# Probability-times-value products spread over every step, and one ScalarE order for odd and even steps

### Which function is being tuned?

```python
q, k, v: (4, 8, 1152, 64);  w_in: (512, 2048);  w_out: (2048, 512);  alpha: (2048,)
q_pool = q.reshape(B, H, S // 2, 2, D).mean(axis=3)            # 576 queries a head
scores = scale * q_pool @ k.T                                  # 576 x 1152
attn = exp(scores - max) ; attn = attn / (attn.sum(-1) + 1e-09)
x = (attn @ v) -> (2304, 512)
h = x @ w_in ; g = max(h, 0) + alpha * min(h, 0) ; out = g @ w_out
```

### What does the change do?

The nine key blocks of a group are spread over four or five consecutive steps, even and odd, and begin with the ninth block (number 8), which now starts the sum; block 7 ends it. Both parities of a pair share one table. The group 0 scale stands in tile 1 for both parities and the group 1 scale in tile 6; the last group 0 scale comes after the step loop. In odd steps ScalarE does the end exponential before its copy, as it does in even steps.

```diff
-    PRODUCT = [{1: (1, 1, (0, 1, 2)), 3: (1, 1, (3, 4, 5)), 5: (1, 1, (6, 7, 8)), 7: (0, 0, (0, 1, 2, 3, 4))},
-               {0: (0, 1, (5, 6, 7, 8)), 2: (1, 1, (0, 1, 2, 3, 4)), 4: (1, 1, (5, 6, 7, 8)),
-                6: (0, 0, (0, 1, 2, 3, 4)), 8: (0, 0, (5, 6, 7, 8))}]
+    PRODUCT = {6: (0, (8, 0)), 7: (0, (1, 2)), 8: (0, (3, 4)), 0: (0, (5, 6, 7)),
+               1: (1, (8, 0)), 2: (1, (1, 2)), 3: (1, (3, 4)), 4: (1, (5, 6)), 5: (1, (7,))}
     INVERT = {5: 0, 0: 1}
-    SCALE = [{0: 0, 6: 1}, {1: 0, 5: 1}]
+    SCALE = {1: 0, 6: 1}
...
             def step(s, pair, left=2):                       # ScalarE
                 t, g = s % TILES, s // TILES % 2
-                if left > 0 and s % 2 == 0:
-                    exponential_cut(s + 1, exp_cut_done)
+                if left > 0:
+                    exponential_cut(s + 1, exp_cut_done if s % 2 == 0 else even_cut_done)
                 if s > 0:
                     act.wait_ge(tr_ready[0], 1).then_inc(tr_ready[0], -1)
                     nc.scalar.activation(pt_half((s - 1) % TILES, 0), half_columns(slot_ps[0][:, :]),
                                          ACT.Copy).then_inc(slot_free[0], 1)
-                if left > 0 and s % 2 == 1:
-
-                    exponential_cut(s + 1, even_cut_done)
                 if left > 0:
                     exponential(s + 1)
...
-                if t in SCALE[g] and pair is not None:       # VectorE
-                    scale(SCALE[g][t], pair + (0 if s < 2 * TILES else 1))
-                    if SCALE[g][t] == 1:
+                if t in SCALE and pair is not None:
+                    scale(SCALE[t], pair + (0 if s < 2 * TILES else 1))
+                    if SCALE[t] == 1:
...
             dve.wait_ge(alpha_in, 16).then_inc(alpha_in, -16)
+            scale(0, NPAIR - 1)
...
                 for a in tiles:                              # TensorE, product
-                    if a == 0:
+                    first = a == KT - 1
+                    if first:
                         pe.wait_ge(pv_free, 1).then_inc(pv_free, -1)
...
-                        cols = pt_last if a == KT - 1 else pt[:, a, :]
+                        cols = pt_last if first else pt[:, a, :]
                         ins = nc.tensor.matmul(pv_ps[h * D:(h + 1) * D, 0:n], v_f[2 * g + h][:, a, :],
-                                               cols[:, at:at + n], start=(a == 0), stop=(a == KT - 1))
-                        if a == KT - 1:
+                                               cols[:, at:at + n], start=first, stop=(a == KT - 2))
+                        if a == KT - 2:
                             ins.then_inc(pv_done, 1)
...
-                if t in PRODUCT[g]:
-                    group, back, tiles = PRODUCT[g][t]
-                    if back == 0:
-                        product(group, g, tiles)
-                    elif pair is not None:
-                        product(group, 1 - g, tiles)
+                group, tiles = PRODUCT[t]
+                if t > 5:
+                    product(group, g, tiles)
+                elif pair is not None:
+                    product(group, 1 - g, tiles)
...
-            product(1, 1, range(KT))                         # after the last step
+            product(1, 1, (KT - 1,) + tuple(range(KT - 1)))
```

### What did one profiled run look like?

One profiled execution on the slowest core, in us unless ns is written; L12 is line 12 of the kernel. 1 busy time (PEld: TensorE's weight loads), 2 busy tenths in 40 slices (PEclk: granted clock), 3 DMA queues, 4 the chain that ended last, 5 costly groups with the idle time before them and its releaser, 6 DMA issues. The chain is left out here.

```text
span 897.7 us, 20876 instructions
## 1 busy us (share of the span) xinstructions
PE 846.3 (94%) x6897; PEld 653.1 (73%) x6897; DVE 517.0 (58%) x792; ACT 424.8 (47%) x939; POOL 406.7 (45%) x320
## 2 busy tenths in 40 slices
PE   2899999999999999999999999999999999999996
PEld 1566666666665656666566899998999998999995
DVE  3677677776777777777774443445444445444442
ACT  2566666666666666766663222224222224222222
POOL 3656557555575556755532223223323323332330
PEclk9999999999999999999999999999999999999999
DMA  7344454434544445434321221223222122312211
GB/s 166 110 121 101 122 144 123 119 94 121 143 124 99 111 125 143 114 99 106 84 81 62 60 70 58 61 67 99 90 60 69 58 71 85 104 58 68 61 36 70
DMA packets 37518, 84.37 MB, mean 94 GB/s; under 512 B 6512, under 2 KB 10608, under 8 KB 37488
## 3 DMA queue, kind: packets, MB, share of 16 engines
q1 hardware_dynamic: 35088, 79.27, 33.0%
q10 hardware_dynamic: 2400, 4.72, 1.5%
HBM read 79.18 MB, written 4.79 MB: 94 GB/s over the span
## 5 line engine op out<-in xcount | busy, mean ns | idle before, releaser
L769 PE MATMUL slot_ps<-kq 128*128 128x384 f32 x1152 | 218.0, 337 | 1.4 <-PEq L766 1.4
L769 PEld LDWEIGHTS slot_ps<-kq 128*128 128x128 f32 x1152 | 204.3, 188 | 11.2 <-issue 3.3
L550 DVE TENSOR_REDUCE neg_max<-s_ps 128x1 f32<-128x1152 f32 x144 | 194.8, 1353 | 20.6 <-DVEq L549 19.9
L785 PE MATMUL s_ps<-kq 128*128 128x512 f32 x720 | 182.4, 394 | 2.1 <-PEq L782 2.1
L690 PE MATMUL s_ps<-kq 64*128 64x512 f32 x960 | 151.5, 424 | 8.9 <-PEq L701 4.4
L453 ACT ACTIVATE e_sb<-s_ps,neg_max 128x1024 f32<-128x1024 f32 x144 | 159.8, 1110 | 0.0
L717 PE MATMUL pv_ps<-pt,v_f 128*64 128x256 f32 (+1 forms) x1152 | 155.1, 412 | 0.2 <-PEq L736 0.2
L785 PEld LDWEIGHTS s_ps<-kq 128*128 128x128 f32 x720 | 133.4, 188 | 26.6 <-issue 3.7
L405 POOL TENSOR_TENSOR kq<-wi_raw,kq 128x512 fp32r<-128x512 f32 x48 | 64.6, 1347 | 152.4 <-POOLq L404 152.4
L413 POOL TENSOR_TENSOR kq<-wo_raw,kq 128x512 fp32r<-128x512 f32 x48 | 64.5, 1343 | 139.6 <-POOLq L412 139.6
L717 PEld LDWEIGHTS pv_ps<-pt,v_f 128*64 128x64 f32 x1152 | 76.7, 136 | 68.7 <-issue 25.5
(11 more groups left out here) (49 smaller groups left out, 699.5 us busy)
## 6 DMA issues: line engine op xcount, KB each, us to landing
q_raw<-in_q SPq DMA_DIRECT2D x62, 320.0 KB, 4.3
k_raw<-in_k SPq DMA_DIRECT2D x62, 288.0 KB, 4.2
wi_raw<-in_w_in SPq DMA_DIRECT2D x48, 256.0 KB, 2.6
wo_raw<-in_w_out SPq DMA_DIRECT2D x48, 256.0 KB, 2.6
v_f<-in_v SPq DMA_DIRECT2D x32, 288.0 KB, 3.7
out<-pt ACTq DMA_DIRECT2D x6, 768.0 KB, 3.9
inv_bc<-sums SPq DMA_DIRECT2D x32, 80.0 KB, 2.6
inv_bc<-sums SPq DMA_DIRECT2D x32, 64.0 KB, 3.7
```

What stands on the lines that cost most here:

```text
L550: nc.vector.tensor_reduce(out=neg_max[:, b:b + 1], in_=s_ps[:, S_AT[b]:S_AT[b] + NKEY], op=ALU.max, axis=AX_X, negate=True).then_inc(max_r ...
L769: ins = nc.tensor.matmul(slot_ps[h][:, 0:TOK], w[i][:, d * P:(d + 1) * P], x[h][:, d * TOK:(d + 1) * TOK], start=(d == 0 and w is wi_hi an ...
L785: ins = nc.tensor.matmul(y_ps[h][t], g[h][:, t * P:(t + 1) * P], w[i], start=(first == 0 and j == 0), stop=(last == 1 and j == 2))
```

### How long did it take before?

| what | value |
|---|---|
| median of 3 runs | 899.95 us (899.53 to 900.66) |
| profiled execution | 899.53 us, span 897.7 us |
| PE busy | 846.3 us (94%) |
| DVE, ACT, POOL busy | 517.0, 424.8, 406.7 us |
| transposes of the probabilities (L731) | x2304, 104.1 us |
| wide scores (L690) | x960, 151.5 us |
| products with the values (L717) | x1152, 155.1 us |

### What was expected?

The prediction took TensorE as nearly the only limit in the attention stage, with waits of about 19 us the most to win. Its sum was 900 - 13 + 4 = 891 us, range 883 to 903.

### What happened to the run time?

Run time went up by 0.75%.

| | before | after |
|---|---|---|
| median | 899.78 us (899.53 to 900.66) | 906.07 us (905.84 to 908.13) |
| ratio to before | | 1.0075, 95% interval 1.0052 to 1.0098 |
| profiled span | 897.7 us | 903.6 us |
| PE busy, L717 / L715 | 846.3, 155.1 us | 853.9, 170.2 us |

The page of the changed kernel; the lines moved, so L715 is now the product, L687 the wide scores, L729 the transposes. Columns as in the page: busy us and mean ns of one, then idle time before them.

The account below looks back on a forecast made before the run.

Parts of the forecast that it names:

- The same matmuls take the same time, so only waits can move: TensorE in the attention stage: every matmul is kept, so waits worth about 19 us are the most to win.
- Most of the wait ahead of the ninth transposes goes, 13 us: TensorE ahead of the ninth transposes: most of the wait, 10.2 us in 300 us, goes, say 13 us.
- Each pair of steps outlasts the loop: Attention stage: nearly every pair carries four blocks, two in the even step, so should outlast bank 2's loop.
- The new ScalarE order costs 4 us: Odd steps: the 1.11 us exponential starts about 0.5 us later, behind the copy; about 4 us taken back.
- The way to the other side: Later exponential exposed in most of 72 pairs, 0.2 to 0.4 us each, costs 14 to 29 us: 908 us; slower 0.16.

### Why was the prediction wrong?

The forecast was 891 us, from 900 us less 13 us of waits that would go and plus 4 us that the new ScalarE order would take back; measured were 906.07 us against 899.78 us, ratio 1.0075 (1.0052 to 1.0098).

**The main cause.** The change cuts the same products into twice as many bursts (runs of product matmuls with nothing between them), and a burst has a price of its own. In TensorE's timeline one to five key blocks of 256 columns take 0.58, 1.02, 1.45, 1.88 and 2.31 us up to the next kind of work: 0.433 us a block and 0.145 us a burst. Eighteen bursts instead of nine in each of eight rounds of 18 steps are 10.4 us more TensorE time; the product's busy time rose by more, from 155.1 to 170.2 us for the same 1152 matmuls, as the end of each burst's rows overlaps the next work. Less waiting gave back 4.6 us. Of the 15 us between the forecast's -9 us and the measured +6.3 us, the bursts are about 10 us, and waits that didn't go are most of the rest. With the products spread but ScalarE's order left alone, the kernel took 909.29 us, 9.3 us more than before: a round of 18 steps was longer by 1.31 us, as much as nine bursts, and its waits were in sum unchanged (4.2 us a round in both).

**The same matmuls take the same time, so only waits can move.** This is the step that failed: the forecast called the waits the most that could be won, "since it keeps every matmul", and gave a larger number of bursts no term. It took a three-block burst of 1.52 us, divided by three and used 0.5 us a block for every length. The row of a shorter or longer burst in the same trace would have shown the constant: four blocks of 320 columns and five differ by 0.54 us, but five take 2.84 us and not 2.70 us. The term that the sum put at nothing is +10.4 us.

**Most of the wait ahead of the ninth transposes goes, 13 us.** Of that wait 10.2 us in 300 us became 3.2 us, so this one line fell as forecast. But not by the levelled load: with the spread alone it was still 9.1 us. Spreading puts half of the work behind the ninth transposes, where it can't cover the wait, so even the pairs of steps that had carried four and five blocks ahead of it and never waited began to (steps 0 and 16: 0.26 and 0.30 us). It was ScalarE's new order that shortened it: put alone into the kernel before, it brought the 10.2 us down to 4.1 us. And other waits came: 3.2 us in 300 us for the product bank, whose scale stands on VectorE behind a row maximum; start to start this is 0.71 us in every round (1.58 us from the wide scores to the product, 0.87 us where nothing is waited for). The net was 4.6 us, not 13 us.

**Each pair of steps outlasts the loop.** The loop is the chain from TensorE's work in PSUM bank 2 through VectorE's row maxima and ScalarE's exponentials back to it, and the forecast held that levelled pairs of steps would be longer than it. In steps 3 and 4, which hold neither a scale nor a sum, the pair took 5.77 us with three blocks and 5.94 us with four, and TensorE still waited 0.3 us in it (0.8 us before): the loop had grown longer together with the load. Which of its links grew wasn't separated. The pair 15+16 lost a block and went from 6.54 to 7.22 us because of the bank wait and 0.3 us of waits behind it; the pair 17+0 got one and went from 5.92 to 6.59 us with no wait at all, just 0.54 us of block and 0.145 us of burst. A levelled count of blocks doesn't level the steps.

**The new ScalarE order costs 4 us.** The sign hangs on where the products are. In the kernel before, the order alone cost 5.4 us (905.40 us), and mostly not by the path that the forecast named. That path, the wide scores waiting for the later exponential, went from 2.5 to 4.5 us in 300 us; the transposes, which the forecast left out, waited 6.7 us for ScalarE's copy, 0.3 us before. With spread products the same order gained 3.2 us (909.29 to 906.07 us), as the copy's delay was covered by the second half of the product. The two halves of the change belong together, yet together they still lose.

**The way to the other side** that the forecast gave, the late exponential in every pair for 908 us, came near the measured time by another road, which is luck: the rows show 1.4 us in 300 us ahead of the wide scores, 2.5 us before, and start to start the delay between transposes and wide scores was 1.3 us a round in both kernels. The late exponential wasn't what made the kernel slower.

The sum with the terms as measured: 899.8 + 10.4 (bursts) - 4.6 (waits) = 905.6 us. The two terms are an account and not two switches. When each burst of the old schedule was cut in two within its step, the pairs of steps in which TensorE waited stayed as they were (5.78 against 5.77 us) and the others paid (6.21 against 5.92 us); the whole kernel took 931.09 us, most of it through a held-up VectorE sum and a lower clock behind it, so its total doesn't weigh the bursts. And with the one-block burst joined to its neighbour the kernel took 912.83 us, although it had two bursts fewer in each round: the waits, for the product bank from 3.2 to 6.1 us, grew by more than the 0.29 us a round that was saved. So the burst price is shown where TensorE is never idle; that it would all come back if the bursts were fewer is not shown. What the 0.145 us consists of stays open; it is the same ahead of 64-row transposes and ahead of 128-row ones (1.02 us for two blocks in both). The rows fit a price of 0.12 to 0.15 us for each change of the matmuls' shape: 0.145 us where a burst adds one change, 0.27 us where one set between transposes and wide scores, which share a shape, adds two, and nothing in the one step of 18 where the work ahead has the product's own shape and no change is added. A round has 39 such changes before and 47 after. No run varied the shape alone, so this is argued and not shown.

### What carries over to other kernels?

Before spreading a burst over more places, read bursts of several lengths from the trace, start to start, and fit a block and a burst term; a mean per block hides the second. Read the granted clock of every variant too: behind a wait of 2.49 us here came 3.4 us at half the clock, which has to be told apart from what the edit itself costs. Then ask of each place whether the work lands ahead of the wait that it should cover or behind it, and whether the engine is what that stretch waits for: in a waiting stretch another burst is free, in a full one it is paid whole. An order of work on a helper engine had no fixed price here (+5.4 us with one schedule, -3.2 us with the other); try it with the schedule that it is meant for.

### What did the runs show of the hardware that was not expected?

- A burst of float32 products costs TensorE about 0.145 us beyond its blocks, also where nothing waits and with the granted clock at 1.0 throughout that stretch. The exception is a burst behind matmuls of its own shape (128*64), which added nothing in step 10 of each round.
- VectorE's sum of two inputs of 4 columns, 0.16 us as a rule, took 2.56 us when a GpSimd subtraction with two inputs in SBUF had begun 0.1 us before it; both ended together. It did so in six of eight rounds of the run in which each burst of the kernel before was cut in two. In the kernel before no such sum took more than 0.21 us. In the changed kernel it happened once, with 5 columns at 69.7 us: 1.80 us, where the GpSimd operation had begun 0.86 us earlier, and again both ended together; from 100 to 400 us no sum took more than 0.27 us. The GpSimd operation was not lengthened: 2.64 us beside the sum, 2.65 us in the kernel before. The Trainium skill (SBUF — State Buffer, Who interferes with whom) says that a VectorE instruction with two SBUF inputs contends with a GpSimd instruction that reads SBUF, and that the later one blocks until the other ends; the trace agrees, 2.56 us beside 2.64 us. A shift of the schedule by a few tenths of a microsecond can so cost whole microseconds, and the lists of waits don't name the cause: it shows as a long instruction.
- In the same run the granted clock fell to 0.50 for 3.4 us with a wait of TensorE of about 2.5 us (during it or within 1.3 us of its end), in the same place of each of six rounds (once for 6.8 us), and was else at 1.0 from 100 us to the end of the stage; two product blocks took 1.91 us then instead of 1.02 us. In the changed kernel, whose longest such waits are 0.6 us from 100 to 400 us, the clock stayed at 1.0 to the end of the stage.
